# Delta-rule attention feeding two expert layers: the first chunk's second step computed without a state

**Profiler page.** One profiled execution on the slowest core, in us unless ns is written; L12 is line 12 of the kernel. 1 busy time (PEld: TensorE's weight loads), 2 busy tenths in 40 slices (PEclk: granted clock), 3 DMA queues, 4 the chain that ended last, 5 costly groups with the idle time before them and its releaser, 6 DMA issues.

```text
span 1041.0 us, 26077 instructions
## 1 busy us (share of the span) xinstructions
PE 989.5 (95%) x11416; PEld 847.6 (81%) x11416; DVE 729.8 (70%) x1094; ACT 505.5 (49%) x813; POOL 324.7 (31%) x383
## 2 busy tenths in 40 slices
PE   4587999999999999999999999999999999999997
PEld 3476878788878888887788887999999999999996
DVE  5945875768586768755654897777777777687775
ACT  3534653563455355344535535545455445454443
POOL 2099358802950691186000673100101001010000
PEclk8659999999999999999999999999999999999999
DMA  8033213102110310011004411002020020000101
GB/s 186 18 71 71 78 48 63 47 2 48 32 47 19 62 46 3 18 33 47 18 2 140 140 55 61 1 1 61 1 58 4 1 61 1 15 16 1 31 1 31
DMA packets 100704, 42.66 MB, mean 41 GB/s; under 512 B 76496, under 2 KB 95952, under 8 KB 100592
## 3 DMA queue, kind: packets, MB, share of 16 engines
q1 hardware_dynamic: 96320, 40.12, 15.3%
q10 hardware_dynamic: 4272, 0.89, 0.5%
HBM read 31.56 MB, written 9.44 MB: 39 GB/s over the span
## 4 chain that ended last, share of the span: by engine, by line
PE 88%; DVE 7%; ACT 2%; issue 1%; DMA 0%; SPq 0%; DVEq 0%; ACTq 0%
PE wide L1388 9%; PE wide L1390 8%; PE wide L1389 8%; PE wide L1413 4%; PE wide L1414 4%; PE wide L1412 4%; PE bank L1389 4%; PE bank L1390 4%; PE bank L1388 4%; PE wide L1408 3%; PE wide L1410 3%; PE wide L1409 3%; PE bank L1410 3%; PE bank L1409 3%; PE bank L1408 3%; PE bank L1412 3%
## 5 line engine op out<-in xcount | busy, mean ns | idle before, releaser
L1388 PE MATMUL wide<-x_hi,wi_hi 128*128 128x512 f32 x408 | 167.2, 410 | 1.5 <-DVE x_lo L845 1.5
L1045 DVE TENSOR_TENSOR g_lo<-tmp,g_hi 128x512 fp32r<-128x512 f32 x192 | 160.0, 833 | 6.6
L1390 PE MATMUL wide<-x_hi,wi_lo 128*128 128x512 f32 x408 | 161.0, 395 | 0.0
L1389 PE MATMUL wide<-x_lo,wi_hi 128*128 128x512 f32 x408 | 160.8, 394 | 0.0
L725 ACT ACTIVATE tmp<-wide 128x512 f32<-128x512 f32 x88 | 52.6, 598 | 205.8 <-PE wide L1390 205.7
L1036 DVE SCALAR_TENSOR_TENSOR tmp<-wide,tmp 128x512 f32<-128x512 f32 x88 | 60.6, 688 | 123.2 <-ACT tmp L729 122.9
L443 POOL TENSOR_TENSOR inv<-inv,blk 128x31 f32<-128x31 f32 (+15 forms) x155 | 116.5, 752 | 12.2
L1043 DVE CAST g_hi<-tmp 128x512 fp32r<-128x512 f32 x192 | 103.4, 539 | 20.1 <-DVE tmp L1036 0.9
L470 POOL TENSOR_TENSOR x_lo<-x_raw,x_hi 128x1536 fp32r<-128x1536 f32 x6 | 23.5, 3910 | 273.1 <-ACT x_hi L504 273.1
L1026 DVE TENSOR_SCALAR tmp<-tmp 128x512 f32<-128x512 f32 x96 | 55.1, 574 | 69.2 <-ACT tmp L716 69.2
L440 POOL TENSOR_TENSOR blk<-blk,inv 128x31 f32<-128x31 f32 (+15 forms) x155 | 93.0, 600 | 12.4
(11 more groups left out here) (139 smaller groups left out, 2187.0 us busy)
## 6 DMA issues: line engine op xcount, KB each, us to landing
stage<-in_moe_w_in SPq DMA_DIRECT2D x32, 192.0 KB, 3.4
stage<-in_moe_w_out SPq DMA_DIRECT2D x8, 768.0 KB, 5.2
qn<-in_q SPq DMA_DIRECT2D x24, 192.0 KB, 3.7
res_v<-in_v SPq DMA_DIRECT2D x24, 192.0 KB, 3.6
x_t<-x_res SPq DMA_DIRECT2D x6, 768.0 KB, 3.6
x_raw<-x_t SPq DMA_DIRECT2D x6, 768.0 KB, 6.3
out_x<-res SPq DMA_DIRECT2D x24, 192.0 KB, 3.0
kn<-in_k SPq DMA_DIRECT2D x40, 96.0 KB, 3.0
```

What stands on the lines that cost most here:

```text
L1045: nc.vector.tensor_tensor(lo, g, hi.bitcast(FP32), ALU.subtract).then_inc(g_ready, 1)
L1388: mm(dst, wi_hi[:, ft, kt, :], hi[:, kt, :], start=(kt == 0), stop=False)
L1389: mm(dst, wi_hi[:, ft, kt, :], lo[:, kt, :], start=False, stop=False)
L1390: last = mm(dst, wi_lo[:, ft, kt, :], hi[:, kt, :], start=False, stop=(kt == KT - 1))
```

**Starting point.**

- time, median of 3 runs: 1042.99 us (1042.28 to 1044.95)
- the profiled execution: its own time, its span: 1042.99 us, 1041.0 us
- busy: TensorE, VectorE, ScalarE, GpSimd: 989.5, 729.8, 505.5, 324.7 us
- TensorE busy of 13 us, from 39, 52, 65, 78, 91, 104 us: 2.24, 11.17, 10.65, 8.85, 11.45, 13.00 us
- granted TensorE clock in the same stretches: 0.67, 0.50, 0.52, 0.87, 1.00, 1.00

**Task.**

```python
k_n = k / (np.linalg.norm(k, axis=-1, keepdims=True) + 1e-06)
for t in range(S):                                  # S = 768, state starts at zero
    y[:, :, t] = einsum('bhd,bhde->bhe', q[:, :, t], state)
    v_old = einsum('bhde,bhd->bhe', state, k_n[:, :, t])
    state = state + beta[t] * einsum('bhd,bhe->bhde', k_n[:, :, t], v[:, :, t] - v_old)
x = y.transpose(0, 2, 1, 3).reshape(B * S, H * D)   # 3072 x 384
h = x @ moe_w_in;  x = softplus(h) @ moe_w_out
h = x @ moe2_w_in; out = (h * cos(h)) @ moe2_w_out
```

**Modification.** The first chunk's second step no longer takes its old values and its read-out from a state. The products of the second step's keys, and of its queries, with the first step's keys are made ahead (`K1`, `X1`) and applied to the first step's deltas (`on_deltas`). Both steps' scores of chunk 0 are masked with the plain mask, so that the read-out is the sum over earlier positions. The state is made once, from both steps, after chunk 0's read-outs (`first_state`). The second step's values and deltas, the cross products and its output have buffers of their own, which lie where the low halves of the weights come later. The second step's read-out collects in two of the layer's accumulator banks. Next to that some work moves: chunk 1's diagonal products on TensorE to between the merges of chunk 0, their transposition on VectorE (`take_diagonal(1)`) from ahead of the first delta to behind the second, the next chunk's squares and their sum into chunk 1, and the loads of q and v to earlier places.

```diff
-FIRST = ("Q0", "P0", "T0", "T1", "S1", ("M1", 0), ("M1", 1), ("F1", 0), "V0", ("F1", 1), "SN0", "KS1", "Y0", "V1", "Q1",
-         "SN1", "P1", "YT0", "Y1", "YT1")
+FIRST = ("Q0", "P0", "K1", "T1", "Q1", "P1", "X1", "T0", "S1", ("M1", 0), ("M1", 1), ("F1", 0), "V0", ("F1", 1), "KS1", "Y0",
+         "V1", "YT0", "SN1")
...
+        sb("soon_in", [P, FT * DM // 2], where=early)
+        key_cross, query_cross, late_pT = (sb(n, [P, U, C], where=early) for n in ("key_cross", "query_cross", "late_pT"))
...
+        sb("soon_out", [P, FT * DM // 2], where=early)
+        delta_0, res_1 = (sb(n, [P, U, D], where=early) for n in ("delta_0", "res_1"))
+        y_late = sb("y_late", [P, U * D], where=early)
...
+    def values_of(c, s):
+
+        if c == 0:
+            return (res_v, delta_0) if s == 0 else (res_1, delta)
+        return res_v, delta
...
+        def take_late_y():
+            for o in range(2):
+                act.wait_ge(out_filled, o + 1)
+                copy(y_late[:, :].rearrange("p (a o e) -> p a o e", o=2, e=D)[:, :, o, :],
+                     acc[1 + o][:, 0:PAIRS * D].rearrange("p (a e) -> p a e", e=D)).then_inc(out_taken, 1)
+
+        def take_late_x():
+            for bb in range(2):
+                at = 256 + bb * P
+                act.wait_ge(out_filled, 3 + bb)
+                copy(x_hi[0][:, :, at:at + P],
+                     acc[1 + bb][:, 0:DM].rearrange("p (k t) -> p k t", t=P)).then_inc(xh_set, 1)
...
 
         def first():
             take_transposes(0, "Q0", qT)
-            take_scores()
+            take_scores("P0", pT)
+            take_scores("K1", key_cross)
+            take_transposes(1, "T1", knT[:, fill_of(1, 1)])
+            take_transposes(0, "Q1", qT)
+            take_scores("P1", late_pT)
+            take_scores("X1", query_cross)
             take_transposes(1, "T0", knT[:, fill_of(1, 0)])
-            take_transposes(1, "T1", knT[:, fill_of(1, 1)])
             take_upper(1, 1, "S1")
             for n in range(3):
...
             fill_first_diagonal(1, 0)
             take_outer(0, 1)
             take_y(0, "Y0")
-            take_transposes(0, "Q1", qT)
+            take_late_y()
             take_x(0, 0, "YT0")
-            take_y(0, "Y1")
-            take_x(0, 1, "YT1")
+            take_late_x()
             high_weights(3)
-            square(2)
...
             after = c + 1 < NCH
-            if 1 < c < NCH - 1:
+            if c == 1:
+                square(2)
+            elif after:
...
+
+        def take_late_x():
+            for bb in range(2):
+                at = 256 + bb * P
+                dve.wait_ge(xh_set, 3 + bb)
+                nc.vector.tensor_tensor(x_lo[0][:, :, at:at + P], acc[1 + bb][:, 0:DM].rearrange("p (k t) -> p k t", t=P),
+                                        x_hi[0][:, :, at:at + P].bitcast(FP32), ALU.subtract).then_inc(out_taken, 1)
...
-        def mask_scores():
-            await_pair(dve, cid(0, "P0"))
-            nc.vector.scalar_tensor_tensor(out=pT[:, :, :], in0=mask[:, :].unsqueeze(1).to_broadcast([P, U, C]), scalar=1.0,
-                                           in1=pT[:, :, :], op0=ALU.subtract, op1=ALU.mult).then_inc(scores_masked, 1)
+        def mask_scores(job, dst):
+            await_pair(dve, cid(0, job))
+            nc.vector.tensor_tensor(dst[:, :, :], dst[:, :, :], mask[:, :].unsqueeze(1).to_broadcast([P, U, C]),
+                                    ALU.mult).then_inc(scores_masked, 1)
 
         def first():
             take_inverse(0)
             turn_inverse(0)
             take_inner(0, 0)
             take_inner(0, 1)
+            dve.wait_ge(consts_set, 3)
+            take_delta(0, 0, "V0")
+            mask_scores("P0", pT)
+            take_rest(0, 1, "KS1")
+            mask_scores("P1", late_pT)
+            take_delta(0, 1, "V1")
             take_diagonal(1)
-            dve.wait_ge(consts_set, 3)
-            mask_scores()
-            take_delta(0, 0, "V0")
-            take_state(0, 0, "SN0")
-            take_rest(0, 1, "KS1")
-            take_delta(0, 1, "V1")
+            take_x(0, 0, "YT0")
+            take_late_x()
             take_state(0, 1, "SN1")
-            take_p(0, "P1")
-            take_x(0, 0, "YT0")
-            take_x(0, 1, "YT1")
             low_weights(2)
 
         def attention(c):
             after = c + 1 < NCH
             if c == 1:
                 take_rest(1, 0, "KS0")
+            yield
+            if c == 1:
                 reduce(2)
-            yield
-            if 1 < c < NCH - 1:
+            elif after:
                 factors(c + 1)
...
+        def cross(job, right):
+
+            n = cid(0, job)
+            await_room(pe, n)
+            await_room(pe, n + 1)
+            for a in range(PAIRS):
+                for o in range(2):
+                    for h in range(2):
+                        rows = slice(Q2 * o, Q2 * o + D)
+                        last = mm(place(n + o)[key_half(h, o), a * C:a * C + C], knT[rows, fill_of(0, 0), a, key_half(h, o)],
+                                  right(rows, a, h, o), start=True, stop=True)
+                    if a == PAIRS - 1:
+                        last.then_inc(filled, 1)
+
+        def other_keys(rows, a, h, o):
+            return knT[rows, fill_of(0, 1), a, key_half(h, o)]
+
+        def other_queries(rows, a, h, o):
+            return qT[rows, a, C * h:C * h + C]
+
+        def on_deltas(out, left, right, done, first=True, final=True):
+
+            for a in range(PAIRS):
+                for o in range(2):
+                    for h in range(2):
+                        at = key_half(h, o)
+                        last = mm(out[o][C * h:C * h + C, a * D:a * D + D], left[at, 2 * a + o, :], right[at, 2 * a + o, :],
+                                  start=first and a == 0, stop=final, skip_group_check=True)
+                    if final and a == PAIRS - 1:
+                        last.then_inc(done, 1)
+
+        def room_for(job):
+            n = cid(0, job)
+            await_room(pe, n)
+            await_room(pe, n + 1)
+            return place(n), place(n + 1)
+
+        def first_state():
+            out = room_for("SN1")
+            for s in range(2):
+                for a in range(PAIRS):
+                    for h in range(2):
+                        for o in range(2):
+                            at = key_half(h, o)
+                            last = mm(out[h][Q2 * o:Q2 * o + Q2, a * D:a * D + D], kn[at, s, 2 * a + o, :],
+                                      values_of(0, s)[1][at, 2 * a + o, :], start=s == 0 and a == 0, stop=s == 1,
+                                      skip_group_check=True)
+                        if s and a == PAIRS - 1:
+                            last.then_inc(filled, 1)
+                if s == 0:
+                    last.then_inc(from_state, 1)
+
+        def turn_late():
+            pe.wait_ge(out_taken, 2)
+            for bb in range(2):
+                for kt in range(KT):
+                    at = bb * DM + kt * P
+                    last = nc.tensor.transpose(acc[1 + bb][:, kt * P:kt * P + P], y_late[:, at:at + P], ident[:, :])
+                last.then_inc(out_filled, 1)
...
             pe.wait_ge(q_loaded, 32)
             transposes(0, "Q0", qn)
             scores(0, 0)
+            cross("K1", other_keys)
+            keys_transposed(1, 1)
+            pe.wait_ge(q_loaded, 64)
+            transposes(0, "Q1", qn)
+            scores(0, 1)
+            cross("X1", other_queries)
             keys_transposed(1, 0)
-            keys_transposed(1, 1)
-            for s in range(2):
-                diagonal_gram(1, s)
             gram(1, 1)
             pe.wait_ge(blanked, 3)
             merge_inner(0, 0)
             merge_inner(0, 1)
+            diagonal_gram(1, 0)
             merge_outer(0, 0)
+            diagonal_gram(1, 1)
             solve_values(0, 0, "V0")
             merge_outer(0, 1)
-            add_to_state(0, 0, "SN0")
-            keys_on_state(0, 1, "KS1")
-            read_out(0, 0, "Y0")
+            await_pair(pe, cid(0, "V0"))
+            on_deltas(room_for("KS1"), key_cross, delta_0, filled)
+            pe.wait_ge(scores_masked, 1)
+            on_deltas(room_for("Y0"), pT, delta_0, filled)
             solve_values(0, 1, "V1")
-            pe.wait_ge(q_loaded, 64)
-            transposes(0, "Q1", qn)
-            add_to_state(0, 1, "SN1")
-            scores(0, 1)
+            on_deltas(acc[1:3], query_cross, delta_0, out_filled, final=False)
+            await_pair(pe, cid(0, "V1"))
+            pe.wait_ge(scores_masked, 2)
+            on_deltas(acc[1:3], late_pT, delta, out_filled, first=False)
             turn_out(0, "YT0", "Y0")
-            read_out(0, 1, "Y1")
-            turn_out(0, "YT1", "Y1")
+            turn_late()
+            first_state()
...
                 if t < TILES:
-                    await_pair(pe, cid(t, "YT1"))
                     if t == 0:
```

(64 more changed lines are left out.)

**Estimate beforehand.** The prediction took dependency chains before the first expert layer, then a nearly always busy TensorE, to bound the kernel. With the 6 us gain lost in the wait, 1043 + 13.3 + 1 gave about 1057 us, range 1051 to 1061.

**Outcome.** Slower: a run takes 1.7% more time than it did.

The changed kernel took 1061.8 us (median of 4, 1058.96 to 1064.9) against 1043.97 us (1042.28 to 1045.76) beside it: a ratio of 1.0171, 95% interval 1.0131 to 1.0211. It is slower by 17.8 us. The profiled execution took 1059.68 us, with a span of 1057.9 us.

What follows compares the result with a forecast made beforehand.

Steps and rivals of the forecast that it cites:

- Step 1: Chunk 0's chain before the first layer: second solve about 70 us, first layer product about 82, a gain of about 6.
- Step 2: Chunk 1's inverse on GpSimd: transposition some 15.5 us later, substitution ending near 126, VectorE's queue going on 13.3 us late.
- Step 3: TensorE behind the wait for chunk 1's inverse: clock at half level for a few microseconds, another 1 us or so.
- The forecast for the other side: If GpSimd's substitution shrinks or VectorE needs it later, the shorter first chain counts alone: 1037 us; chance of faster 0.05.

**Why the prediction was right in its mechanism and wrong in its size.**

The prediction said 1057 us (1051 to 1061): 1043, plus 13.3 us by which chunk 1's inverse comes late, plus 1 us for the clock behind the wait. The kernel took 1061.8 us, slower by 17.8. So the direction and the cause were right, and the two added terms, 14.3 together, were too small.

**The main cause was named, and is shown.** The change turns chunk 1's diagonal blocks on VectorE behind the second step's delta instead of ahead of the first delta. GpSimd's substitution, which makes the inverse, starts when they are turned, and VectorE's queue has the layer's activations behind the operation that takes up the inverse. The substitution started at 78.0 us instead of 58.9, the inverse was taken up at 128.5 instead of 112.7, and VectorE waited 18.5 us for it, where before it had come 2.1 us after the last step. Moving that one transposition in the kernel before, and nothing else, gave 1062.2 us, the same loss. The changed kernel with 16 of the 31 substitution steps left out, so that nothing waits for the inverse, took 1041.8 us, while the kernel before with the same cut took 1041.7. So the loss is that wait; the low clock behind it adds some microseconds, as told below.

**Step 1, chunk 0's attention gets 6 us shorter: about right at its end in this trace, wrong on the way.** The first layer product did start 5.6 us earlier (82.50 for 88.12). But the prediction put the second step's solve at 70 us, and it came at 73.68, where it had been at 73.59. What the state product and the state update had given was used up ahead of it. TensorE's timeline of the changed kernel shows the place: half of the outer merge of chunk 0, the second half of chunk 1's diagonal products and the first step's solve.

```profile
57.08 1.59 PE L1208 MATMUL bank<-aT,inv 32*32 32x32 f32 x51
60.00 0.57 PE L1208 MATMUL bank<-aT,inv 32*32 32x32 f32 x13 [1.33 <-issue]
60.50 1.43 PE L1182 MATMUL wide<-knT 48*32 48x32 f32 x114
63.82 0.36 PE L1182 MATMUL wide<-knT 48*32 48x32 f32 x14 [1.89 <-issue]
64.11 1.96 PE L1240 MATMUL bank<-res_v,aT 64*64 64x48 f32 x64
```

The first solve starts at 64.11 instead of 58.92. The diagonal products moved from TensorE's free time during the inversion onto the path: 1.65 us at 55.50, and 3.7 us from 60.50, of which 1.9 us is a gap marked "issue"; a gap of 1.3 us stands in the merge between them. A count by matmul durations leaves the gaps out, and the prediction, which named the two halves, gave them no price. What was gained ahead of the layer was gained behind the second solve.

That the end came out near 6 us is partly luck. In two other traces with the same orders of TensorE and VectorE up to there, of the kernel with the filled wait and of the one with the short substitution, the gap in the merge was 2.8 us instead of 1.3, the second solve came at 75.05 and 75.17, and the first layer product at 85.81 and 84.88: a lead of 2.3 and 3.2 us over the kernel before.

**Step 2, how late the inverse comes: the term that failed most.** Because the second solve was put at 70, the transposition that starts the substitution was put 15.5 us late. It was 19.1 late (76.72 for 57.61). The substitution itself took 50.4 us instead of 51.7, which gave 1.3 back. The inverse was taken up 15.8 us late where 13.3 was forecast: 2.5 us of the miss.

**Step 3, the clock behind the wait: mis-sized as well.** It was given 1 us. In the profiled execution the matmuls behind the wait started 0.43 us apart instead of 0.23, and 1.7 us were lost from taking the inverse to the outer merge (17.4 us against 15.7). With the wait filled by matmuls that no result uses, the clock stayed at full level and the same stretch took 15.6 us. In two other kernels with such a wait, the kernel before with the late transposition and the changed one with the early transposition, the half level lasted some 12 us behind it and the stretch took 21.1. The changed kernel's four executions fall into 1059.0 and 1059.7, and 1063.9 and 1064.9; the profiled one is of the first pair. The mean granted clock on record is 0.974 and 0.970 for the first pair, 0.959 and 0.956 for the second. So a longer half level in the second pair is likely, but no trace of one was taken. In the kernel before with the late transposition one of the two quicker executions had a low mean as well (0.964, the slower ones 0.961 and 0.963), so the mean alone doesn't settle it.

**The sum of the miss.** The profiled execution was 16.9 us longer than that of the kernel before. That is the forecast 14.3, plus 2.5 from the inverse and 0.7 from the clock, less 0.6 behind the merge. The median lies 0.9 further off because of the slower pair of executions, and the prediction counted from 1043, while the kernel before took 1044.0 beside the changed one.

On the clock, the Trainium skill, "TensorE: Matmul & The Clock Gate" (What's actually happening), says that TensorE's clock gate has two levels only and that how long the low one lasts at a kernel's start varies from run to run. The traces agree on the levels: the granted clock is 0.50 or 1.00 wherever a stretch has one level. The page speaks of a kernel's start; behind the waits in the middle of these kernels the low level also lasted differently, some 4 us in the changed kernel and some 12 in the two others.

**The forecast for the other side was wrong.** It said that with the inverse in time the kernel would take 1037 us, all of the 6 us lead kept. With 16 of the 31 substitution steps left out, and so the inverse in time, it took 1041.8, the same as the control, the kernel before with that cut (1041.7). The lead is used up before the inverse is needed. In the changed kernel itself VectorE's queue came to the inverse at 110.0 us, 2.7 us ahead of 112.70, where the prediction had put 106. With the cut, the lead over the control was 3.7 us at the first layer product, 4.8 at the first product of an activation (91.86 for 96.62) and 1.7 at chunk 1's inner merge (119.20 for 120.93). In that stretch TensorE waited 0.67 us for ScalarE and 0.64 and 0.95 us for VectorE, where the control has no wait: 2.3 of the 3.0 us. VectorE was busy for 24.1 of the 26 us from 91 to 117 us, in the control for 20.1. That points to VectorE setting the pace there and not the start of the layer; no run tested it by itself. One difference between the two is that GpSimd, which started late, still worked until 108.7 us in the changed kernel with the cut and stood idle in the control, and VectorE's operations were longer beside it (2.13 us for 1.76 for the scaling of the keys). It doesn't explain the loss of the lead: over the uncut kernel before, whose GpSimd works there too, the lead falls as well, from 4.7 us (91.86 for 96.52) to 1.8 (119.20 for 121.04).

**Putting the transposition back doesn't save the change.** With it ahead of the first delta the changed kernel took 1054.0 us, and with TensorE's diagonal products back in their place too 1053.5, still 10 us over the kernel before. In the first, the inverse was 5.4 us late, because the diagonal products end at 64 us. In the second it was 8.1 us late. There the products of the second step's keys and queries with the first step's keys, made ahead, fill the time in which TensorE did the diagonal products off the path. The inner merge moves from 52.1 to 56.8, and ScalarE's half of the weights from 45.5 to 58.5; GpSimd's split, which needs that half and stands ahead of the substitution, moves from 52.1 to 60.1. In the traced execution of the second the 9.8 us of loss are these 8.1 and 1.9 us behind the wait, less 0.3 behind the outer merge. In that of the first, 14.5 us, they are 5.4, another 5.4 behind the wait, and 3.6 behind the outer merge, where the clock fell to half once more. How the parts stand in the other executions isn't known; the four of each spread over 8.1 and 5.9 us.

**What to carry to other kernels.**

Before an operation is moved, ask who starts when it is done: here a transposition of 1.2 us opened a 50 us chain on another engine. The chain's end showed as no wait in the profile of before, but the 2.1 us between its end and its use were all the slack that there was, and the 19.1 us by which the transposition moved came out as 17.8 us of time. In VectorE's queue the late inverse stopped all that stood behind it, so the shorter path to the queue only turned into a longer wait in it (18.5 us for an inverse that came 15.8 late). And free time of an engine beside a serial stretch may be in use already: the cross products that were put into it pushed chunk 1's products out.

**What was not expected of the hardware.**

What TensorE lost to its clock behind one long wait didn't follow the wait's length: after waits of 19.4 and 9.0 us the stretch from taking the inverse to the outer merge took 1.7 and 1.9 us longer than in the kernel before, after waits of 13.0 and 9.8 us 5.4 us longer. One execution of each was traced.

Rows of many small matmuls had "issue" gaps of 1.2 to 2.8 us inside, in which TensorE waited for nothing that the profile shows. In the four traces with TensorE's order of the changed kernel they stood at the same places, after 51 matmuls of the outer merge and after 114 of the diagonal products, but the first of them was 1.2, 1.3, 2.8 and 2.8 us long. No run here shows what they are.
